# Four schedule edits in a fused attention and two-layer MLP kernel: values a slot later, the first two iterations reordered, a clamp form in the last, and split waits

### What does this kernel compute?

```python
kv_flat = mean_pool_4x4(kv).reshape(768, 128) @ w_sr          # k = v = kv_flat
a = softmax(q @ k.T / sqrt(128))                               # 12288 tokens x 768 keys
x = a @ v                                                      # 12288 x 128
h = x @ w1_in;  g = maximum(0.01 * h, h);  x2 = g @ w1_out     # 128 -> 2048 -> 128
h = x2 @ w2_in
g = where(h >= 1, h, where(h <= -1, 0, (h + 1) ** 2 / 4))
out = g @ w2_out                                               # 2048 -> 128
```

### What does the change do?

The values product moves one slot later, and its last chunk goes ahead of the second MLP in slot 15. In iteration 0, the normalisation of block 1 goes to VectorE, the transposes go behind the MLP product, and the last score tile of block 2 moves to iteration 1. Iteration 1 delays the scores of block 3 by two slots and their square transposes by four. The buffers for squares are laid out so that a DMA moves one contiguous run of 768 numbers in a partition, where it moved six of 128. In iteration 24 the activation is made from a clamp on VectorE and a square on ScalarE, in place of a scaled ReLU on ScalarE and a min-multiply on VectorE, and VectorE's maximum is issued one chunk behind the clamp. In four places (values, first slot of each MLP's inner product, outer product of the last block) the first two matmuls wait for the high part only.

```diff
-VALUE_SLOT = {9 + k: k for k in range(KC)}
+VALUE_SLOT = {10 + k: k for k in range(KC)}
-FIRST_NORMALISE = {2: 0, 3: 1, 5: 2, 6: 3}
-NEXT_SCORE = {9 + 2 * t: t for t in range(SUB)}
+NEXT_SCORE = {9 + 2 * t: t for t in range(SUB - 1)}
+SECOND_SCORE_LAG, SECOND_BLOCK_LAG = 2, 4
+def slots(do, s):
+    return (s - SECOND_SCORE_LAG, s - SECOND_BLOCK_LAG) if do.second else (s, s)
...
 # SyncE, moving the squares
-                        sp.dma_start(moved_by_quad[j * SQ:(j + 1) * SQ, :, i, :],
-                                     squares_by_quad[i * SQ:(i + 1) * SQ, :, j, :]).then_inc(pT_moved, 16)
+                        sp.dma_start(moved[j * SQ:(j + 1) * SQ, i * KEYS:(i + 1) * KEYS],
+                                     squares[i * SQ:(i + 1) * SQ, j * KEYS:(j + 1) * KEYS]).then_inc(pT_moved, 16)
...
 # ScalarE
+                        if not do.mlp1:
+                            act.wait_ge(clamped, s + 1)
+                            nc.scalar.activation(g2[s % RING], g2[s % RING], ACT.Square, bias=0.5,
+                                                 scale=0.5).then_inc(squared, 1)
-                        if s == FC - 1:
-                            split_queries(3)
+                        if do.second and s == 1:
+                            exponentials(2, SUB - 1)
+                            split_queries(3)
...
 # VectorE
+                def clamp(s):
+                    n = (j - 1) * FC + s
+                    dve.wait_ge(h2_ready, n + 1)
+                    dve.wait_ge(g2_split, n - RING + 1)
+                    nc.vector.tensor_scalar(g2[s % RING], h2_banks(do)[s % len(h2_banks(do))], -1.0, 1.0,
+                                            ALU.max, ALU.min).then_inc(clamped, 1)
+                            normalise(1, FIRST_EXP[s])
+                    elif do.second and s == 0:
+                        transpose_squares(2, SUB - 2)
+                        row_max(2, SUB - 1)
+                            clamp(s)
+                            if s > 0:
+                                above(s - 1)
+                        if block_at in BLOCK_SLOT:
+                            transpose_squares(j + 2, BLOCK_SLOT[block_at])
...
 # TensorE
-            def product(out, w_hi, w_lo, m_hi, m_lo, start, stop):
+            def product(out, w_hi, w_lo, m_hi, m_lo, start, stop, lo_ready=None):
                 nc.tensor.matmul(out, w_lo, m_hi, start=start, stop=False)
                 nc.tensor.matmul(out, w_hi, m_hi, start=False, stop=False)
+                if lo_ready is not None:
+                    pe.wait_ge(*lo_ready)
                 return nc.tensor.matmul(out, w_hi, m_lo, start=False, stop=stop)
-                lag2, early = (LAG2, 1) if do.mlp1 else (LAG2 + 1, 2)
+                lag2 = LAG2 if do.mlp1 else LAG2 + 1
+                early = 1 if do.attend else 2
+                    if do.values and not do.first and s == FC - 1:
+                        values(j + 1, VALUE_SLOT[s], None)
+                    elif do.second and s == 0:
+                        score(2, SUB - 1)
```

More of the change, by code:

```diff
@@ L55 @@
 SPLIT_SLOT = {7 + k: k for k in range(KC)}
-VALUE_SLOT = {9 + k: k for k in range(KC)}
+VALUE_SLOT = {10 + k: k for k in range(KC)}
+assert max(VALUE_SLOT) == FC - 1
 BLOCK_SLOT = {2 * t + 3: t for t in range(SUB)}
@@ L67 @@
 FIRST_EXP = {1: 0, 2: 1, 4: 2, 5: 3}
-FIRST_NORMALISE = {2: 0, 3: 1, 5: 2, 6: 3}
 FIRST_TRANSPOSE = {7 + i: (2 * i, 2 * i + 1) for i in range(KC // 2)}
 FIRST_VALUE = {8 + i: (2 * i, 2 * i + 1) for i in range(KC // 2)}
-NEXT_SCORE = {9 + 2 * t: t for t in range(SUB)}
-NEXT_EXP = {10: 0, 12: 1, 14: 2, 15: 3}
-NEXT_NORMALISE = {11: 0, 13: 1, 15: 2}
-NEXT_BLOCK = {12: 0, 14: 1}
+NEXT_SCORE = {9 + 2 * t: t for t in range(SUB - 1)}
+NEXT_EXP = {10 + 2 * t: t for t in range(SUB - 1)}
+NEXT_NORMALISE = {11 + 2 * t: t for t in range(SUB - 1)}
+NEXT_BLOCK = {12 + 2 * t: t for t in range(SUB - 2)}
 NEXT_Q_SLOT = 6
-Parts = namedtuple("Parts", "mlp1 mlp2 mlp2_end values attend split_q first")
+SECOND_SCORE_LAG, SECOND_BLOCK_LAG = 2, 4
+Parts = namedtuple("Parts", "mlp1 mlp2 mlp2_end values attend split_q first second")
 def parts(j):
-    return Parts(j < NB, 1 <= j <= NB, 2 <= j <= NB + 1, j + 1 < NB, j + 2 < NB, j + 3 < NB, j == 0)
+    return Parts(j < NB, 1 <= j <= NB, 2 <= j <= NB + 1, j + 1 < NB, j + 2 < NB, j + 3 < NB, j == 0, j == 1)
+def slots(do, s):
+    return (s - SECOND_SCORE_LAG, s - SECOND_BLOCK_LAG) if do.second else (s, s)
 STEADY = range(2, NB - 3)
@@ L139, in build, with by_quad @@
         out_sb = stage[0][:, 0:TB]
[L140 to L143, removed]
+        squares_by_tile = squares.rearrange("p (q k t r) -> p t k q r", q=QUADS, t=SUB, r=SQ)
+        pT_raw = [moved.rearrange("p (q k c) -> p k q c", q=QUADS, c=P)[:, k] for k in range(KC)]
+        def by_quad(chunk):
+            return chunk[:].rearrange("p (q c) -> p q c", q=QUADS)
         hidden = ctx.enter_context(nc.psum_tensor("hidden", [P, 2 * HBANKS * TB], F32))
@@ L174, in scores_of @@
                 return scores
-            return {0: first_scores[t], 1: (scores, second_scores)[t % 2], 2: second_scores}[a]
+            if a == 2:
+                return second_scores if t < SUB - 1 else scores
+            return {0: first_scores[t], 1: (scores, second_scores)[t % 2]}[a]
         def probsT_of(a, k):
@@ L221, in build @@
             sem("g2_hi_done"), sem("g2_split"), sem("g2_used"))
+        clamped, squared = sem("clamped"), sem("squared")
         block = ctx.enter_context(nc.Block())
@@ L314, in iteration @@
                         pool.wait_ge(pT_hi_done, KC * (j + 1) + k + 1)
-                        nc.gpsimd.tensor_tensor(pT_lo[k][:], pT_raw[k], pT_hi[k][:].bitcast(F32),
+                        nc.gpsimd.tensor_tensor(by_quad(pT_lo[k]), pT_raw[k], by_quad(pT_hi[k]).bitcast(F32),
                                                 ALU.subtract).then_inc(pT_split, 1)
@@ L322, in iteration @@
                                                 ALU.subtract).then_inc(g2_split, 1)
-                    if do.split_q and s == (FC - 1 if do.first else SPLIT_Q_SLOT):
+                    if do.second and s == 0:
+                        split_queries(3)
+                    if do.split_q and not do.first and s == SPLIT_Q_SLOT:
                         split_queries(j + 3)
@@ L350, in transposed_hi @@
                     act.wait_ge(pT_moved, 16 * MOVES * (a - BY_PE + 1))
-                source = probsT_of(a, k) if by_pe(a) else pT_raw[k]
-                nc.scalar.activation(pT_hi[k][:], source, ACT.Copy).then_inc(pT_hi_done, 1)
+                source, out = (probsT_of(a, k), pT_hi[k][:]) if by_pe(a) else (pT_raw[k], by_quad(pT_hi[k]))
+                nc.scalar.activation(out, source, ACT.Copy).then_inc(pT_hi_done, 1)
             def attended_hi(a):
@@ L390, in iteration @@
                 for s in range(FC):
+                    at, _ = slots(do, s)
                     if do.mlp2_end and s == LAG2:
@@ L406, in iteration @@
                         n = (j - 1) * FC + s
[L407 to L411, removed]
+                        if not do.mlp1:
+                            act.wait_ge(clamped, s + 1)
+                            nc.scalar.activation(g2[s % RING], g2[s % RING], ACT.Square, bias=0.5,
+                                                 scale=0.5).then_inc(squared, 1)
+                        else:
+                            act.wait_ge(h2_ready, n + 1)
+                            if not (isinstance(j, int) and n < RING):
+                                act.wait_ge(g2_split, n - RING + 1)
+                            nc.scalar.activation(g2[s % RING], h2_banks(do)[s % len(h2_banks(do))], ACT.Relu,
+                                                 bias=0.5, scale=0.5).then_inc(ramp_done, 1)
                     if do.first:
@@ L429, in iteration @@
                             transposed_hi(j + 1, SPLIT_SLOT[s])
-                        if isinstance(j, int) and j == 1 and s == 0:
+                        if do.second and s == 1:
+                            exponentials(2, SUB - 1)
+                            split_queries(3)
+                        if do.second and s == 2:
                             normalise(2, SUB - 1)
-                        if do.attend and s in EXP_SLOT:
-                            exponentials(j + 2, EXP_SLOT[s])
+                        if do.attend and at in EXP_SLOT:
+                            exponentials(j + 2, EXP_SLOT[at])
                     if do.mlp2 and s > 0:
@@ L436, in iteration @@
                     if not do.first:
-                        if do.attend and s in NORMALISE_SLOT:
-                            normalise(j + 2, NORMALISE_SLOT[s])
+                        if do.attend and at in NORMALISE_SLOT:
+                            normalise(j + 2, NORMALISE_SLOT[at])
                         if do.split_q and s == SPLIT_Q_SLOT:
@@ L477, in transpose_squares @@
                     dve.wait_ge(pT_moved, 16 * MOVES * (a - BY_PE))
```

(104 more changed lines are left out.)

2 lines of the change are left out of this document (removed).

### What does the profiler show before the change?

One profiled execution on the slowest core, in us unless ns is written; L12 is line 12 of the kernel. 1 busy time (PEld: TensorE's weight loads), 2 busy tenths in 40 slices (PEclk: granted clock), 3 DMA queues, 4 the chain that ended last, 5 costly groups with the idle time before them and its releaser, 6 DMA issues.

```text
span 1357.0 us, 20348 instructions
## 1 busy us (share of the span) xinstructions
PE 1322.8 (97%) x5792; PEld 1063.7 (78%) x5792; DVE 1047.4 (77%) x1616; ACT 936.0 (69%) x1695; POOL 776.8 (57%) x556
## 2 busy tenths in 40 slices
PE   5999999999999999999999999999999999999997
PEld 4777888888888888788887888888888888877784
DVE  6568878778778787787787877877878778777677
ACT  2666767667677676676776766767767667666655
POOL 2616466475574665755746657557466575565546
PEclk9999999999999999999999999999999999999999
DMA  9010220211202202112022021020220210201000
GB/s 358 16 37 18 63 55 8 62 27 35 62 0 62 54 8 62 31 31 62 3 59 54 8 62 35 27 62 6 56 54 8 62 39 23 55 19 37 8 1 16
DMA packets 82744, 59.11 MB, mean 44 GB/s; under 512 B 6688, under 2 KB 74400, under 8 KB 82080
## 3 DMA queue, kind: packets, MB, share of 16 engines
q1 hardware_dynamic: 82720, 58.81, 16.2%
HBM read 17.89 MB, written 6.29 MB: 18 GB/s over the span
## 4 chain that ended last, share of the span: by engine, by line
issue 43%; POOL 31%; PE 17%; DVE 4%; ACT 1%; SPq 1%; POOLq 1%; DMA 1%; ACTq 0%; DVEq 0%
POOL g_lo L320 22%; POOL pT_lo L315 8%; PE hidden L595 2%; PE hidden L597 2%; PE hidden L596 2%; PE sums L595 2%; PE sums L597 2%; PE sums L596 2%; POOL q_lo L288 2%; DVE stages L533 1%; PE attn L595 1%; DVE stages L539 1%; PE attn L597 1%; PE attn L596 1%; SPq L261 1%
## 5 line engine op out<-in xcount | busy, mean ns | idle before, releaser
L320 POOL TENSOR_TENSOR g_lo<-stages,g_hi 128x512 fp32r<-128x512 f32 x384 | 530.9, 1383 | 521.8 <-ACT g_hi L388 520.1
L549 DVE SCALAR_TENSOR_TENSOR g_lo<-hidden,g_hi 128x512 fp32r<-128x512 f32 x384 | 262.4, 683 | 213.0 <-ACT g_hi L401 212.9
L401 ACT ACTIVATE g_hi<-hidden 128x512 fp32r<-128x512 f32 x384 | 229.7, 598 | 254.6 <-PE hidden L597 247.9
L533 DVE SCALAR_TENSOR_TENSOR stages<-stages 128x512 f32<-128x512 f32 x384 | 302.5, 788 | 20.5 <-ACT stages L410 18.7
L410 ACT ACTIVATE stages<-hidden 128x512 f32<-128x512 f32 x384 | 230.7, 601 | 69.7 <-PE hidden L597 44.1
L539 DVE TENSOR_TENSOR stages<-hidden,stages 128x512 f32<-128x512 f32 x384 | 265.5, 691 | 13.2
L388 ACT ACTIVATE g_hi<-stages 128x512 fp32r<-128x512 f32 x384 | 242.3, 631 | 36.7 <-DVE stages L539 36.5
L315 POOL TENSOR_TENSOR pT_lo<-stages,pT_hi 128x512 fp32r<-128x512 f32 x132 | 198.4, 1503 | 0.0
L595 PE MATMUL sums<-g_hi,w2o_lo 128*128 128x512 f32 x384 | 152.9, 398 | 4.3 <-POOL g_lo L320 2.8
L595 PE MATMUL hidden<-x_hi,w1i_lo 128*128 128x512 f32 x384 | 152.5, 397 | 4.1 <-DVE g_lo L549 2.6
L595 PE MATMUL hidden<-x_hi,w2i_lo 128*128 128x512 f32 x384 | 152.4, 397 | 0.7 <-DVE x_lo L586 0.6
(11 more groups left out here) (110 smaller groups left out, 2020.0 us busy)
## 6 DMA issues: line engine op xcount, KB each, us to landing
stages<-stages SPq DMA_DIRECT2D x352, 96.0 KB, 2.2
q_raw<-qT SPq DMA_DIRECT2D x24, 256.0 KB, 2.7
stages<-kvT SPq DMA_DIRECT2D x12, 512.0 KB, 8.7
outT<-stages SPq DMA_DIRECT2D x24, 256.0 KB, 2.0
stages<-w_out SPq DMA_DIRECT2D x2, 1024.0 KB, 14.0
stages<-w_in SPq DMA_DIRECT2D x2, 1024.0 KB, 14.0
stages<-w_inT SPq DMA_DIRECT2D x1, 1024.0 KB, 13.9
probs<-w_sr SPq DMA_DIRECT2D x1, 64.0 KB, 1.9
```

The source lines that it names most:

```text
L320: nc.gpsimd.tensor_tensor(g2_lo[s % RING][:], g2[s % RING], g2_hi[s % RING][:].bitcast(F32), ALU.subtract).then_inc(g2_split, 1)
L401: nc.scalar.activation(g1_hi[s % RING][:], h1[s % HBANKS], ACT.Relu).then_inc(g1_hi_done, 1)
L533: nc.vector.scalar_tensor_tensor(g2[s % RING], g2[s % RING], 1.0, g2[s % RING], ALU.min, ALU.mult).then_inc(bent_done, 1)
L549: nc.vector.scalar_tensor_tensor(g1_lo[s % RING][:], h1[s % HBANKS], 0.0, g1_hi[s % RING][:].bitcast(F32), ALU.max, ALU.subtract).then_inc ...
```

### What were the times without the change?

| | |
|---|---|
| median of 3 runs | 1360.33 us |
| profiled execution, its own time | 1358.82 us |
| its span | 1357.0 us |
| TensorE matmul busy | 1322.8 us, 97%, 5792 matmuls |
| VectorE, ScalarE, GpSimd busy | 77%, 69%, 57% |
| granted clock, mean | 0.997 of full speed |
| granted clock at 80 to 120 us | 0.91 |
| TensorE at 160 to 215 us | 54.90 us busy, 243 matmuls |
| TensorE at 600 to 1100 us | 498.88 us busy, no wait listed |
| L539 `above`, VectorE, mean | 691 ns |
| L549 `g1_lo`, VectorE, from PSUM, mean | 683 ns |
| L320 `g2_lo`, GpSimd, mean | 1383 ns |
| L388 `g2_hi` and L410, ScalarE, mean | 631 and 601 ns |
| 16 DMAs of one block's squares from 91.05 us | issued over 11.67 us |

### What was predicted before the run?

TensorE, busy 97%, was taken as the bound. Iteration 1 gave 7.6 us, block changes 0.5 us, iteration 24 4.0 and 0.4 us: 12.5 us off 1360.3 us is 1347.8 us; predicted 1348.0 us, range 1344.0 to 1354.0 us.

### Did it help?

Change in run time: -1.3%.

The kernel after takes 1341.78 us (median of four runs, 1340.72 to 1342.23), the kernel before 1360.28 us beside it (1358.62 to 1360.64). The ratio is 0.9865, with a 95% interval of 0.9848 to 0.9882: faster by 18.5 us. The forecast was 1348.0 us, from 1344.0 to 1354.0 us, so the direction was right and the gain was 1.5 times the 12.3 us foreseen, outside the range.

The account below looks back on a forecast made before the run.

Parts of the forecast that it names:

- the steady loop should stay where it is: Steady loop: work per matmul unchanged and no wait listed between 600 and 1100 us, so no gain there.
- split waits are small: Block changes of the first iterations: shorter waits for low parts add perhaps 0.5 us.
- 7.6 us forecast for waits and clock: Iteration 1: TensorE waits of 2.16 and 2.61 us go, plus 2.8 us of low clock behind them.
- The wait behind the moved squares: Iteration 1: the 2.61 us wait goes, its transpose coming four slots later behind larger DMA packets.
- The wait for the queries of block 3: Iteration 1: the 2.16 us wait for their low half goes, as they are asked for two slots later.
- 4.4 us forecast: Iteration 24: 4.0 us from shorter chunks, 0.4 us from one matmul instead of three behind the low half.
- the 1.46 us put down for GpSimd and its latency: Iteration 24: GpSimd's 1.39 us with a little latency sets the chunk, down from 1.71 us; 4.0 us saved.
- The fear of a late attention output: Next block's first product: values one slot later cost 0.69 us in 22 iterations, 15 us, giving 1362.9 us; slower 0.03.

### Why the direction was right and the size wrong

**The main cause.** The kernel became 18.5 us faster because TensorE, which bounds it, lost pauses in several places. The largest part, 7.5 us of 18.1 us of span in 18 iterations and about 0.8 us more in the two behind them, is a wait of 0.4 us per iteration: the values product stood one slot too early for its low half, which GpSimd made only after another low half in its queue. With the values product moved one slot and nothing else changed, the old kernel took 1350.4 us against 1359.58 us, and an iteration 53.69 us instead of 54.10 us. With that move and its split wait taken out of the new kernel, an iteration took 54.10 us again and the kernel 1352.92 us. The other parts are waits and low clock in iterations 0 and 1 (3.1 us), low parts awaited at two late block changes (1.2 us), and the last iteration (5.4 us).

**The step that failed: "the steady loop should stay where it is".** The forecast put the gain of the loop at nothing; it was 7.5 us. The step was read from a list of matmul waits that was empty between 600 and 1100 us and from 498.88 us busy of 500 us. Records of matmuls last 0.39 us and start 0.23 us apart, so the first 0.16 us of a pause lies under the record before it; of the 0.38 us lost per iteration only 0.11 us showed as idle, too short to be listed, and 500 - 498.88 = 1.1 us in nine iterations is about that. The weight load in the same place had a bracket of 0.54 us with GpSimd's `pT_lo` as releaser, and counting starts would have shown a step of 0.50 us in place of 0.23 us. The Trainium skill, in Perfetto Trace Analysis, section Identifying the Most-Contended Engine, says that matmul busy time is not a good measure of closeness to the limit, because pipelined matmuls look smaller in the trace, and that the busy share of weight loads is one of two measures to use instead. This trace agrees that the share misleads: from 600 to 1100 us matmuls were 99.8% busy, while 0.8% of the time could still be removed. The reason differs here, since the records are longer than the spacing and hide gaps. Weight loads were 80.7% busy before and 81.6% after, so their share did move with the gain.

The total looks closer than its parts. The loop gave 7.5 us more than foreseen and iterations 0 and 1 gave 4.5 to 5 us less, and the two misses partly cancelled.

**A step that held for the wrong reason: split waits are small.** With a split wait the first two of a product's three matmuls wait for the high part only. The forecast gave such shorter waits 0.5 us at the block changes of the first iterations. In the new kernel the split wait of the values does nothing, because the later slot had already removed the wait: without it 1341.42 us against 1341.78 us. Yet with the values at their old slot the split wait alone brought the iteration to 53.73 us, since two matmuls of 0.23 us cover a delay of 0.3 us. The two edits remove the same wait; either is nearly enough, and they do not add up. At the first products of an iteration waits did shrink. The old 1.50 us wait for the first attention output is 0.78 us, now behind the high part. Two waits near the end, listed as 0.3 us and costing 0.6 us each, are gone, though there the order of the last products changed too, and no run separates it from the split wait. With the later slot alone in the old kernel each of the two still cost 0.3 us.

**Iterations 0 and 1: 7.6 us forecast for waits and clock, 3.1 us found.** The wait behind the moved squares (2.61 us) and its low clock did go, worth 4.9 us by the spacing of starts: squares are transposed four slots later. By these rows the delay would be just enough alone: the 16 DMAs start at 98.73 us in the new kernel, and with the old 11.67 us to issue and 1.7 us to land they would be done near 112.1 us (an estimate), just before the transpose at 112.23 us. The larger packets cut the issuing to 10.12 us. No run takes the two apart. The wait for the queries of block 3 did not go. The forecast took the two slots of delay as if they were free time; the score of the last tile of block 2 had been put in front of them, and the queries can only be split behind its maximum and exponential. GpSimd then split the first activation ahead of the queries. The wait was 2.88 us instead of 2.16 us, and the low clock behind it stayed (1.7 us in both kernels). With the two GpSimd operations exchanged the wait fell to 1.36 us and the kernel took 1339.44 us. The transposes of block 1 also waited 1.8 us instead of 1.2 us, and two waits listed as 0.6 and 0.7 us, which cost 0.9 us each, are new. The 3.1 us are one pair of executions; the start of the same code came out 1.5 us longer in another.

**Iteration 24: 4.4 us forecast, 5.4 us found.** VectorE's pair of 1.06 + 0.69 us set 1.71 us a chunk, as forecast; with the old form (scaled ReLU, min-multiply, maximum) put back the chunk was 1.70 us and the kernel took 1346.07 us, 4.3 us more than the new one. The term was a little undersized: the chunk fell to 1.40 us, the six matmul spacings of TensorE, and not to the 1.46 us put down for GpSimd and its latency. The forecast took GpSimd's 1.39 us from the old trace; with the min-multiply of VectorE gone the same operation took 1.30 us, so GpSimd did not set the pace. The Trainium skill, in GPSIMD Engine Reference, section Specifications, says that GpSimd shares its SBUF interfaces with VectorE and contends with VectorE instructions that have two SBUF inputs. The traces agree, in both directions: the min-multiply, with two SBUF inputs (both are its own tile), took 1.06 us in iteration 24 while GpSimd ran, and 0.69 us in the loop where GpSimd stood idle; the clamp, whose input lies in PSUM, took 0.69 us beside GpSimd, and GpSimd's operation took 1.30 us beside the clamp and 1.39 us beside the min-multiply.

**The fear of a late attention output was unfounded.** It was the strongest case for slower, at one product (0.69 us) per iteration. With the slot alone moved in the old kernel, none of the 18 iterations had a spacing of matmuls above 0.27 us, at the block change or elsewhere. The larger DMA packets (26424 instead of 82744) did not touch the loop: with them, and the values back at the old slot and behind the low half, an iteration took 54.10 us.

**One coupling was not foreseen.** In the new kernel the late slot of the values is also what makes the delayed scores of iteration 1 fit, because both use one PSUM bank. With the values back at the old slot the product waited 2.1 us for the last exponential and the clock fell behind it: the first store came at 154.52 us, and at 155.62 us with the split wait kept, instead of 150.46 us. So the move of one slot is worth more in the new kernel than in the old one. With all three matmuls of the values behind the low half, it is 11.5 us in the new kernel (1352.92 against 1341.42 us) and 9.2 us in the old one, and 7.4 us of each lie in the loop.

### What carries over to other kernels?

Where an engine is pipelined, take the spacing of starts and the period of the loop, divide by the work, and look at the rows of weight loads for brackets; a "97% busy" engine with an empty list of waits can hide a pause that is repeated in every iteration. When an operation is moved behind others, ask whether its producer moves too, and in which order the producer's engine serves its queue. Two edits against one wait save it once.

### What did the runs show of the hardware?

The clock fell to the lower of its two levels behind short waits. In the new kernel TensorE waited 0.63 us and then 2.88 us, ran seven matmuls, and only then had seven spacings of 0.43 us; the granted clock from 91.5 to 94.5 us was 0.50. With the second wait cut to 1.36 us the slow stretch still came, at once behind the wait, and cost about as much: the summed excess of spacing over 0.23 us was 1.6 us, against 1.7 us. In those two executions halving the wait gave back the wait and next to nothing of the clock. The cost is not fixed, though: four more traces with the wait at 2.9 us show 1.7, 1.7, 2.5 and 2.7 us, so one trace with the short wait can't tell whether it costs less on average. The Trainium skill, in TensorE: Matmul & The Clock Gate, section What's actually happening, says that only the levels of 1.2 and 2.4 GHz exist and that the lower follows an idle stretch. In the new kernel the spacings of 128x512 matmuls are 0.42 to 0.43 us or 0.22 to 0.25 us, with few others, where the level changed or a wait ended; this agrees with two levels.
